# VectorE passes over two SBUF tiles moved to PSUM operands in an mLSTM and two-layer expert kernel

**Trace summary.** How to read it: one execution, slowest core, us unless ns; L and a number is a source line. 1 busy time by engine, 2 the same in 40 slices (tenths; PEclk the granted TensorE clock), 3 DMA queues, 4 the chain that set the end, 5 groups by cost and what they waited for, 6 DMA issues and landing times.

```text
span 657.3 us, 9849 instructions
## 1 busy us (share of the span) xinstructions
PE 613.0 (93%) x3748; PEld 550.0 (84%) x3748; DVE 286.3 (44%) x521; ACT 169.4 (26%) x360; POOL 183.7 (28%) x117
## 2 busy tenths in 40 slices
PE   3775999999999999879999999999999999999998
PEld 2674798897888977769899999999989999999998
DVE  2767354454544555664533333333333333333333
ACT  2353444224433333221211121111111111111120
POOL 3567553332633413665211232032320000000000
PEclk9999999999999999999999999999999999999999
DMA  5594333320230001123010011101110000000012
GB/s 194 190 312 145 85 94 93 94 76 17 92 92 0 0 21 40 77 88 129 1 48 9 32 50 40 38 12 40 49 42 1 1 0 1 1 0 1 1 41 80
DMA packets 11603, 38.25 MB, mean 58 GB/s; under 512 B 1552, under 2 KB 3504, under 8 KB 11568
## 3 DMA queue, kind: packets, MB, share of 16 engines
q1 hardware_dynamic: 11568, 37.75, 17.9%
HBM read 35.68 MB, written 2.06 MB: 57 GB/s over the span
## 4 chain that ended last, share of the span: by engine, by line
PE 62%; issue 18%; DVE 8%; POOL 8%; DMA 2%; ACT 2%; SPq 0%; POOLq 0%; ACTq 0%; DVEq 0%
PE bank L400 10%; PE bank L402 10%; PE bank L401 10%; PE bank L392 7%; PE bank L391 7%; PE bank L393 7%; POOL g_lo L216 4%; PE bank L388 4%; PE bank L389 4%; DVE g_lo L216 2%; DVE yatt L645 2%; POOL qc L783 2%; DVE gbuf L665 1%; ACT gbuf L544 1%; DMA qk<-qk_d 1%
## 5 line engine op out<-in xcount | busy, mean ns | idle before, releaser
L400 PE MATMUL bank<-dn_hi,g_lo 128*128 128x320 f32 x576 | 181.8, 316 | 7.7 <-DVE ysum L673 6.2
L402 PE MATMUL bank<-dn_hi,g_hi 128*128 128x320 f32 x576 | 178.9, 311 | 0.0
L401 PE MATMUL bank<-dn_lo,g_hi 128*128 128x320 f32 x576 | 178.7, 310 | 0.0
L587 ACT ACTIVATE g_hi<-bank 128x512 fp32r<-128x512 f32 x96 | 57.4, 598 | 273.6 <-PE bank L393 273.6
L749 DVE SCALAR_TENSOR_TENSOR g_lo<-bank,g_hi 128x512 fp32r<-128x512 f32 x96 | 66.3, 692 | 119.9 <-ACT g_hi L587 119.7
L400 PEld LDWEIGHTS bank<-dn_hi,g_lo 128*128 128x128 f32 x576 | 108.8, 189 | 11.0 <-DVE ysum L673 6.9
L391 PE MATMUL bank<-xT,up_hi 128*128 128x512 f32 (+1 forms) x288 | 113.1, 393 | 0.0
L392 PE MATMUL bank<-xT,up_lo 128*128 128x512 f32 (+1 forms) x288 | 113.1, 393 | 0.0
L393 PE MATMUL bank<-xT,up_hi 128*128 128x512 f32 (+1 forms) x288 | 112.8, 392 | 0.0
L401 PEld LDWEIGHTS bank<-dn_lo,g_hi 128*128 128x128 f32 x576 | 108.9, 189 | 1.0
L402 PEld LDWEIGHTS bank<-dn_hi,g_hi 128*128 128x128 f32 x576 | 108.9, 189 | 0.0
(11 more groups left out here) (99 smaller groups left out, 574.1 us busy)
## 6 DMA issues: line engine op xcount, KB each, us to landing
up_raw<-up_d SPq DMA_DIRECT2D x12, 768.0 KB, 5.5
dn_raw<-down_d SPq DMA_DIRECT2D x12, 640.0 KB, 4.0
negB<-floors_d SPq DMA_DIRECT2D x12, 512.0 KB, 3.8
kvo<-kvo_d SPq DMA_DIRECT2D x12, 488.0 KB, 6.2
qk<-qk_d SPq DMA_DIRECT2D x24, 160.0 KB
carB<-carries_d SPq DMA_DIRECT2D x24, 80.0 KB
out_d<-acc SPq DMA_DIRECT2D x2, 640.0 KB, 3.3
out_d<-acc SPq DMA_DIRECT2D x4, 160.0 KB, 1.8
```

The costliest lines, as they stand in the source:

```text
L400: mm(dst[:, 0:DM], g_lo[:, par, f, toks], dn_hi[s][:, f, :], start=f == 0, stop=False)
L401: mm(dst[:, 0:DM], g_hi[:, par, f, toks], dn_lo[s][:, f, :], start=False, stop=False)
L402: last = mm(dst[:, 0:DM], g_hi[:, par, f, toks], dn_hi[s][:, f, :], start=False, stop=f == NF - 1)
L587: go(g_hi[:, j % 2, f, :], UPB[f][:, :], ACT.Relu).then_inc(hi2_done, 1)
```

**Old kernel.**

- median of 3 runs: 656.63 us (656.12 to 659.14)
- span of the profiled execution: 657.3 us
- its instructions: 9849
- PE busy (TensorE matmul): 613.0 us (93%)
- DVE (VectorE): 286.3 us (44%)
- ACT (ScalarE): 169.4 us (26%)
- POOL (GpSimd): 183.7 us (28%)
- L645 DVE yatt<-yatt,floor, two SBUF tiles, x12: mean 1608 ns, shortest 0.49 us
- L617 DVE state<-state,decay, two SBUF tiles, x12: mean 1187 ns, undisturbed 0.33 us
- L216 DVE g_lo<-gbuf,g_hi, two SBUF tiles, x16: mean 1351 ns, undisturbed 0.68 us
- L614 DVE pT<-bank,pT, one of them PSUM, x24: mean 686 ns (pairs beside GpSimd: 1.29 us for two)
- L640 DVE yatt<-yatt,bank, one of them PSUM, x24: mean 318 ns

**Reference program.**

```python
batch, n_heads, seq, head_dim = (2, 8, 768, 40)
for t in range(S):                                   # attention
    m_new = np.maximum(f_gate[:, :, t] + m, i_gate[:, :, t])
    f_stab = np.exp(f_gate[:, :, t] + m - m_new)
    i_stab = np.exp(i_gate[:, :, t] - m_new)
    C = f_stab * C + i_stab * np.einsum('bhd,bhe->bhde', vt, kt)
    n = f_stab * n + i_stab * kt
    h_tilde = np.einsum('bhde,bhe->bhd', C, qt)
    denom = np.maximum(np.abs(np.einsum('bhd,bhd->bh', n, qt)), 1.0)
    y[:, :, t] = 1.0 / (1.0 + np.exp(-o_gate[:, :, t])) * h_tilde / denom
h = x @ w_in                                         # 1536 x 320 @ 320 x 2048
g = h * (1.0 / (1.0 + np.exp(-1.702 * h)))
x = g @ w_out
for e in range(4):                                   # experts, 320 -> 1024 -> 320
    out += p[:, e:e + 1] * (np.maximum(x @ w1[e], 0.0) @ w2[e])
```

**Modification.** The gated numerator is written back to its PSUM bank, and the multiply by floor reads it there, in two halves. The state is updated by four passes (one for each pair of heads) that fade and add at once, with the decay as a scalar per partition. In the group without attention, the four UPB banks each hold one tile, the gated g is written over the bank, and ScalarE's g_hi and VectorE's g_lo read it there; the waits are placed accordingly. The semaphores faded and num_read are gone, and what waited for num_read waits for y_done.

```diff
--- before.py
+++ after.py
@@ -132,7 +132,7 @@
     floor, _, _ = sb("floor", [P, H], F32)
     aT, _, _ = sb("aT", [P, NROW], F32)
     wT, _, _ = sb("wT", [P, NROW], F32)
-    decay, _, _ = sb("decay", [P, NU, HALF], F32)
+    decay, _, _ = sb("decay", [P, NU * HALF], F32)
     ident, _, _ = sb("ident", [P, P], F32)
     ident_b, _, _ = sb("ident_b", [P, P], BF16)
     probs, _, _ = sb("probs", [P, NU, NE], F32)
@@ -165,6 +165,10 @@
 
         return DNB if alone and q % 2 else NUM
 
+    def up_bank(i, with_attention):
+
+        return UPB[i % 2] if with_attention else UPB[i]
+
     def state_bank(alone):
 
         return UPB[1] if alone else SCO[0]
@@ -197,8 +201,8 @@
         sem, ("arg_done", "qc_done", "kw_done", "exp_done", "og_done"))
     sco_done, inter_done, state_done, num_done, xT_done = map(
         sem, ("sco_done", "inter_done", "state_done", "num_done", "xT_done"))
-    p_done, faded, state_full, num_read, y_done, xhi_done, xlo_done, unit_chain = map(
-        sem, ("p_done", "faded", "state_full", "num_read", "y_done", "xhi_done", "xlo_done", "unit_chain"))
+    p_done, state_full, gated, y_done, xhi_done, xlo_done, unit_chain = map(
+        sem, ("p_done", "state_full", "gated", "y_done", "xhi_done", "xlo_done", "unit_chain"))
     whi_act, whi_pool, wlo_done = map(sem, ("whi_act", "whi_pool", "wlo_done"))
     up_done, tanh_done, g_done, ghi_done, glo_done, dn_done, dn_read = map(
         sem, ("up_done", "tanh_done", "g_done", "ghi_done", "glo_done", "dn_done", "dn_read"))
@@ -209,12 +213,11 @@
     LINKS = 3
     dyn = bass.ds
 
-    def lo1(eng, e, g, q, i):
+    def lo1(eng, e, g, q, i, full):
 
         tile = NF * (HB1 * g + q) + i
         eng.wait_ge(ghi_done, tile + 1)
-        e.tensor_tensor(g_lo[:, q % 2, i, :], gbuf[:, i % 2, :], g_hi[:, q % 2, i, :].bitcast(F32),
-                        ALU.subtract).then_inc(glo_done, 1)
+        e.tensor_tensor(g_lo[:, q % 2, i, :], full, g_hi[:, q % 2, i, :].bitcast(F32), ALU.subtract).then_inc(glo_done, 1)
 
     block_cm = nc.Block()
     block = block_cm.__enter__()
@@ -334,9 +337,9 @@
                 if later:
                     pe.wait_ge(state_full, u)
                     if not alone:
-                        pe.wait_ge(num_read, u)
+                        pe.wait_ge(y_done, u)
                     elif q >= 2:
-                        pe.wait_ge(num_read, u - 1)
+                        pe.wait_ge(y_done, u - 1)
                 for j in range(HALF):
                     for half in range(2):
                         last = mm(num[half][:, j * V1:(j + 1) * V1], qc[rows(half), j * P:(j + 1) * P], state[rows(half), j, :],
@@ -411,9 +414,14 @@
                         pe.wait_ge(xlo_done, UPG * g + UPG)
                     if i == 0:
                         pe.wait_ge(wlo_done, 2 * q + 1)
-                    if slot >= 2:
+                    if not with_attention:
+                        if q > 0:
+                            pe.wait_ge(glo_done, NF * (n - 1) + i + 1)
+                        elif i == 3:
+                            pe.wait_ge(x2lo_done, UPG * g + 1)
+                    elif slot >= 2:
                         pe.wait_ge(g_done, NF * n + i - 1)
-                    up_tile(UPB[i % 2], q, i, g * GT).then_inc(up_done, 1)
+                    up_tile(up_bank(i, with_attention), q, i, g * GT).then_inc(up_done, 1)
                 else:
                     if i == 0:
                         pe.wait_ge(wlo_done, 2 * q + 2)
@@ -427,7 +435,7 @@
                 if with_attention:
                     for uq, stage in att_stages(slot, BESIDE, BESIDE_PITCH):
                         attention(UPG * g + UPG + uq, uq, g + 1, stage, True, False)
-            pe.wait_ge(num_read, units)
+            pe.wait_ge(y_done, units)
             keep_warm(NUM[1], 6)
             out_transpose(g, UPG - 1, units)
             pe.wait_ge(x2lo_done, UPG * g + UPG)
@@ -539,14 +547,17 @@
                 tile = NF * (HB1 * g + q) + i
                 if kind == "up":
                     act.wait_ge(up_done, tile + 1)
-                    if slot >= 2:
+                    if not with_attention:
+                        if slot >= 2:
+                            act.wait_ge(g_done, tile - 1)
+                    elif slot >= 2:
                         act.wait_ge(glo_done, tile - 1)
-                    go(gbuf[:, i % 2, :], UPB[i % 2][:, :], ACT.Tanh, scale=GELU / 2).then_inc(tanh_done, 1)
+                    go(gbuf[:, i % 2, :], up_bank(i, with_attention)[:, :], ACT.Tanh, scale=GELU / 2).then_inc(tanh_done, 1)
 
                 if pending is not None:
                     ptile, pq, pi = pending
                     act.wait_ge(g_done, ptile + 1)
-                    go(g_hi[:, pq % 2, pi, :], gbuf[:, pi % 2, :], ACT.Copy).then_inc(ghi_done, 1)
+                    go(g_hi[:, pq % 2, pi, :], gbuf[:, pi % 2, :] if with_attention else UPB[pi][:, :], ACT.Copy).then_inc(ghi_done, 1)
                     pending = None
                 if kind == "up":
                     pending = (tile, q, i)
@@ -614,13 +625,11 @@
                     v.tensor_tensor(pT[:, half, :], SCO[half][:, :], pT[:, half, :], ALU.mult).then_inc(p_done, 1)
             if stage == STATE:
                 dve.wait_ge(inter_done, u + 1)
-                v.tensor_tensor(state[:, :, :], state[:, :, :],
-                                decay[:, dyn(u, 1), :].rearrange("p u j -> p (u j)").unsqueeze(2).to_broadcast([P, HALF, V1]),
-                                ALU.mult).then_inc(faded, 1)
                 dve.wait_ge(state_done, u + 1)
-                dve.wait_ge(faded, u + 1)
-                v.tensor_tensor(state[:, :, :], state_bank(alone)[:, 0:HV].rearrange("p (h d) -> p h d", h=HALF),
-                                state[:, :, :], ALU.add).then_inc(state_full, 1)
+                for j in range(HALF):
+                    last = v.scalar_tensor_tensor(state[:, j, :], state[:, j, :], decay[:, dyn(u * HALF + j, 1)],
+                                                  state_bank(alone)[:, j * V1:(j + 1) * V1], ALU.mult, ALU.add)
+                last.then_inc(state_full, 1)
             if stage == FINISH:
                 for half in range(2):
                     heads = slice(half * HALF, (half + 1) * HALF)
@@ -637,13 +646,16 @@
                 dve.wait_ge(og_done, u + 1)
                 for half in range(2):
                     heads = slice(half * HALF, (half + 1) * HALF)
-                    last = v.scalar_tensor_tensor(yatt[:, heads, :], yatt[:, heads, :], 1.0,
-                                                  num[half][:, 0:HV].rearrange("p (h d) -> p h d", h=HALF)[:, :, 0:D],
-                                                  ALU.add, ALU.mult)
-                last.then_inc(num_read, 1)
-                dve.wait_ge(num_read, u + 1)
-                v.tensor_tensor(yatt[:, :, :], yatt[:, :, :], floor[:, :].unsqueeze(2).to_broadcast([P, H, D]),
-                                ALU.mult).then_inc(y_done, 1)
+                    top = num[half][:, 0:HV].rearrange("p (h d) -> p h d", h=HALF)[:, :, 0:D]
+                    last = v.scalar_tensor_tensor(top, yatt[:, heads, :], 1.0, top, ALU.add, ALU.mult)
+                last.then_inc(gated, 1)
+                dve.wait_ge(gated, u + 1)
+                for half in range(2):
+                    heads = slice(half * HALF, (half + 1) * HALF)
+                    top = num[half][:, 0:HV].rearrange("p (h d) -> p h d", h=HALF)[:, :, 0:D]
+                    last = v.tensor_tensor(yatt[:, heads, :], top, floor[:, heads].unsqueeze(2).to_broadcast([P, HALF, D]),
+                                           ALU.mult)
+                last.then_inc(y_done, 1)
             if stage == TRANSPOSE:
                 dve.wait_ge(xhi_done, u + 1)
                 x_lo(x_bank(alone), u).then_inc(xlo_done, 1)
@@ -662,7 +674,8 @@
                 if kind == "up":
 
                     dve.wait_ge(tanh_done, NF * n + i + 1)
-                    v.scalar_tensor_tensor(gbuf[:, i % 2, :], gbuf[:, i % 2, :], 1.0, UPB[i % 2][:, :],
+                    src = up_bank(i, with_attention)[:, :]
+                    v.scalar_tensor_tensor(gbuf[:, i % 2, :] if with_attention else src, gbuf[:, i % 2, :], 1.0, src,
                                            ALU.add, ALU.mult).then_inc(g_done, 1)
                 else:
                     dve.wait_ge(dn_done, UPG * n + i + 1)
@@ -673,7 +686,8 @@
                         v.scalar_tensor_tensor(ysum[:, i, :], DNB[i % 2][:, 0:DM], 0.5, ysum[:, i, :],
                                                ALU.mult, ALU.add).then_inc(dn_read, 1)
                 if not with_attention and slot > 0 and MOE_SLOTS[slot - 1][0] == "up":
-                    lo1(dve, v, g, *MOE_SLOTS[slot - 1][1:])
+                    lq, li = MOE_SLOTS[slot - 1][1:]
+                    lo1(dve, v, g, lq, li, UPB[li][:, :])
                 for uq, stage in stages:
                     if stage not in EARLY:
```

(4 more changed lines are left out.)

**Predicted.** The prediction took GpSimd as the opening's limit once VectorE's standstills go, TensorE as the middle's, and standing g_lo passes as idling TensorE in the last feed-forward group. 656.6 - 15 - 6 = 635.6 us; predicted 635.5, range 629 to 643.

**After the run.** Faster: a run takes 2.9% less time than it did.

The changed kernel took 637.21 us (median of 4 runs, 636.57 to 640.44), the kernel before 657.54 us beside it (656.12 to 659.14). The ratio is 0.9706, with a 95% interval of 0.9676 to 0.9736. The span of the profiled execution went from 657.3 to 635.2 us, 22.1 us less.

The account below looks back on a forecast made before the run.

Parts of the forecast that it names:

- Passes with a PSUM operand run freely beside GpSimd: Opening attention-only stage: the new forms run undisturbed, about 0.6 us for two output multiplies, 0.7 us for four state passes.
- The rival: Passes still reading SBUF once stand behind GpSimd, now as more instructions; about 2 us lost, 659 us; slower given 0.02.
- The opening gives 15 us: Opening attention-only stage: first g_lo 14.6 us earlier, the next perhaps a further 1 to 2 us; counted as 15.
- the new limit: Opening: GpSimd becomes the limit, 27.3 us of work after its dn_lo at 30.9, first g_lo near 58.5 us.
- The next g_lo: End of the opening: GpSimd's second g_lo, no longer waiting for ScalarE, may give a further 1 to 2 us.
- late transfers: Opening: transfers arriving late would halve its gain, giving 643 us.
- the first multiply: Opening: output multiply taking 7.71 us instead of 0.49; the first 7.7 us delay unit 2's loads and everything after.
- The middle gives nothing: Middle stretch: TensorE's own, busy 152.9 of 157 us, so the change gives about nothing.
- The third group gives 6 us: Last feed-forward group: g_lo up to 3.56 us against 0.68 alone; of 11.6 us idle and clock loss, 6 counted.
- the discount: Last feed-forward group: of 11.6 us of TensorE idle and lowered clock only 6 counted, turns between stages keeping the rest.

**Why the total was right and its parts were not.**

**The main cause.** In the kernel before, VectorE passes with two SBUF operands stood still for as long as GpSimd read SBUF: a multiply of 0.49 us took 7.71 us, a fade of 0.33 us took 5.83, g_lo 3.56 instead of 0.68. The change takes one SBUF operand out of each. That these standstills, not the form of the instructions or the waits, made the time was shown by leaving VectorE as it was and letting GpSimd write its low parts as zeros without reading: that kernel took 638.8 us against 658.5 before (ratio 0.9718, 0.9659 to 0.9778). The same zeros in the changed kernel gave 636.3 us. So about 2.5 us are left for everything else that the change does. Writing zeros also takes GpSimd less time than the subtraction, but in the changed kernel, where nothing stands, that was worth only 0.9 us (637.2 to 636.3, measured in different sets). The same passes put back one at a time brought their standstills and 6 to 11 us each.

The rule in the Trainium skill, SBUF — State Buffer, section "Who interferes with whom", has a VectorE instruction with two SBUF inputs contend with a GpSimd instruction that reads SBUF and not with one that only writes it. This case agrees on both halves: with GpSimd writing zeros the multiply stood until GpSimd's last instruction that reads had ended, and was through 0.35 us later, during the memset.

**Passes with a PSUM operand run freely beside GpSimd.** The prediction took this from passes that had kept 0.64 us each, and it held: g_lo from a PSUM bank took 679 to 693 ns in all 16, the two halves of the output multiply 0.56 us together (0.6 was predicted), the four state passes 0.76 us (0.7). These read the state and, as a scalar per partition, the decay from SBUF beside their PSUM operand, and none of the 48 stood (249 to 259 ns). The rival, that they would still stand behind GpSimd and end at 659 us, fell with it.

**The opening gives 15 us: over-sized, it gave 10.0 in the traces.** The first feed-forward matmul moved from 66.4 to 56.4 us, the first g_lo from 73.1 to 63.5. The step that failed is the new limit. The prediction held that GpSimd's 27.3 us of work, run without gaps, would set the end, with the first g_lo at 58.5 us. GpSimd had its work done at 60.0 and then waited 3.5 us for g_hi; with 11.5 us of its work taken out by the zeros, the first feed-forward matmul still came at 55.0 us, and g_lo started at 62.4. The trace of the kernel before already had the sign: its first g_lo had waited 4.2 us for g_hi, which follows the first feed-forward matmul by some 7 us (66.4 to 73.1 before, 56.4 to 63.5 after). The next g_lo, for which a further 1 to 2 us was allowed, waited 2.1 us for its g_hi as before.

The limit that came in its place is TensorE, which the prediction did not price for this stage. The traces show it; no run changed TensorE's own work. The second unit's scores start at 22.7 us before and at 24.0 us after. From there to the first feed-forward matmul TensorE has some 27.3 us of work in both; its idle time fell from 16.4 to 5.1 us. That is 11.3 us less; the later start takes 1.4 us of it back, which leaves the 10.0 but for rounding. Between 24 and 52 us it is busy for 26.4 of 28 us in the changed kernel, so outputs come at 24.8, 34.7, 43.6 and 53.9 us. The idle time that is left is one wait for a load (1.5 us) and two that end the stage (2.0 us for the last output, 1.5 us for its transposed low part). The load of the unit two further on takes long (from the output at 24.8 to 32.8 us), but TensorE is busy with the unit between meanwhile. So late transfers, which the prediction named as what could halve the gain, cost 1.5 us there and perhaps the 1.4 us of the later start. In kernels with the same opening the start moved between 22.3 and 24.0 us, and the opening's end with it, between 54.0 and 56.4.

**Both attention parts are needed.** The prediction put the opening's gain on the first multiply. With the multiply alone put back the kernel took 648.5 us and the opening 68.5 us, with the fade alone put back 645.5 and 64.7, with neither 637.2 and 56.4; the opening before, with both, took 66.4. So the credit to the first multiply failed as a step too: freeing it while the fade stays gains 1.7 us of the 10, since the standstill moves. With the multiply free, the fade of the fourth unit stood for 12.13 us; with the fade free, the multiply of the fourth unit stood for 5.99. The prediction also passed over a third long standstill on that path, the third unit's multiply in the kernel before:

```profile
51.12 5.96 DVE L645 TENSOR_TENSOR yatt<-yatt,floor 128x320 f32<-128x320 f32 x1
```

**The middle gives nothing.** It held: 170.2 us before, 170.7 after. TensorE bounds the groups with attention beside them: it was busy for 166.2 of the 170.7 us.

**The third group gives 6 us: under-sized, it gave 12.4 in the traces and 12.1 by the medians** with its part alone undone (649.3 against 637.2 us). The mechanism held. The step that failed is the discount: the prediction saw 8.1 us of idle and 3.5 us of lowered clock and left half to turns between stages; the turns kept 0.2 us. Over the whole stretch the idle was 7.8 us and went to 0.2; the mean granted clock of 0.95 over 74.85 us cost 3.7 us and went to 1.00; the remaining 1.1 us is the difference between 67.1 - 3.7 us of work at full clock and 62.2, for which no run shows a cause. The clock's part is not there in every execution: with the third group alone undone and the clock at 1.00 the stretch took 71.1 us, so without it the change gives 8.7 us. The two banks more and the looser waits aren't the main cause: with them, but g in SBUF, the stretch took 70.6 us with 7.1 us of idle, and without them, but with GpSimd's low parts as zeros, 64.1. That kernel with g in SBUF took 643.5 us as a whole, though, 6.3 above the changed kernel and 5.7 below the one with the third group undone; its clock was 1.00 in all runs, and whether the banks spared the clock was not tried. The idle came from one place, the read of the down product by VectorE, for which TensorE waited 7.7 us in all. For 6.2 us of it the read was behind g_lo passes that stood or that such passes had made late; for the other 1.5 us it was behind a g_lo of 0.68 us, late after one that had stood for 2.61.

**The sum.** 15 + 6 = 21 us was forecast and 10.0 + 12.4 - 0.5 + 0.1 = 22.0 measured in the traces (20.3 in the medians). That 635.5 us lies 1.7 us from the 637.2 is luck in part: an opening over-sized by 5 us and a third group under-sized by up to 6 cancelled.

**To carry to other kernels.**

Look for VectorE instructions with two SBUF operands whose longest time is far above their shortest, and hold them against GpSimd's timeline: if they end with a GpSimd instruction, try one operand in PSUM, or a scalar per partition, first. Remove all such passes of a chain together: here, removing one moved the standstill to another. When a stall is taken out, add up what work every other engine, TensorE above all, still has in the stretch, and take the largest as the new limit. Idle time that has a single releaser can be counted at its full size; the clock it costs came and went between executions here.

**What the runs showed of the hardware that was not expected.**

A standing VectorE pass can stand through several GpSimd instructions in a row, not only the one that it met. The fade of 0.33 us stood through five of them, 12.13 us in all. At other turns a pass did get in, and then GpSimd stood: a g_lo ended 0.6 us into GpSimd's following cast, and the cast took 1.94 us instead of 1.47, as these rows of GpSimd's and VectorE's timelines of the kernel before show. GpSimd's rows have no gap at either kind of turn, so what lets a pass in stays open.

```profile
266.43 3.29 POOL L828 TENSOR_TENSOR dn_lo<-dn_raw,dn_hi 128x1280 fp32r<-128x1280 f32 x1
269.66 1.94 POOL L826 CAST up_hi<-up_raw 128x1536 fp32r<-128x1536 f32 x1
```

```profile
268.22 2.04 DVE L216 TENSOR_TENSOR g_lo<-gbuf,g_hi 128x512 fp32r<-128x512 f32 x1
```

The clock's part of a stall is not steady. In the kernel before, after an idle of 3.31 us, the matmuls that took 0.31 us took 0.47 for some 3 us, at a granted clock of 0.57 of full, which is near the lower of the two levels (1.2 of 2.4 GHz):

```profile
290.00:294.50 4.50, 1.19 (x8) 0.93 (x8) 3.79 (x4) 1.75 (x3) 3.31 (x1) 1.00 0.01 2
294.50:298.00 3.50, 3.50 (x16) 3.50 (x17) 1.25 (x3) 0.00 (x0) 0.00 (x0) 0.57 0.00 0
```

With the third group alone undone, idles of at most 1.9 us at the down product left the clock at 1.00 in the profiled execution; two of its four runs had 0.994 and 0.995. The time goes with it, if not strictly: in one set of seven runs of the kernel before, those at a clock of 1.00 took 654.4 to 656.6 us and those at 0.994 to 0.997 took 658.5 to 661.1. In the other set of seven the two overlap (655.8 to 658.2 and 656.2 to 661.0). The changed kernel with zeros for the low parts, at 0.999 and 1.00, spread over 1.8 us.
